# A chunked delta-rule attention: base level taken from SBUF, small scale work moved to GpSimd, another order of the inverse and of the first chunk

## What was changed

- The base level. Before, TensorE multiplied the matrix by an identity, which put its transpose into PSUM; VectorE copied the 2x2 blocks from there into V and transposed V into T0. Now VectorE copies the 2x2 blocks from the matrix in SBUF into T0 under a lower mask, and transposes T0 into V. ScalarE presets T0 with the identity in place of V's level 0.
- The squares. GpSimd folds the 48 squares of a row to 24 and then to 12; VectorE reduces 12 in place of 48 (chunk 0 goes as before).
- The coefficients. The two small products go from VectorE to GpSimd, except for chunk 0; `inverse` keeps the sum and the reciprocal on VectorE, and stands ahead of the two `start` calls in the body, where `coefs` stood behind them.
- The first chunk: the state buffers are zeroed on GpSimd and no longer on VectorE; half 0 starts its base level before half 1's matrix; the second root comes before the presets of E.

```diff
     j = np.arange(C)[None]
-    cols = [j == i, -1.0 * (j < i), j > i]
-    for s in [1] + LEVELS:
+    cols = [j == i, -1.0 * (j < i), j > i, (i // 2 == j // 2) & (j < i)]
+    for s in LEVELS:
         cols.append((i // (2 * s) == j // (2 * s)) & (j % (2 * s) >= s) & (i % (2 * s) < s))
...
     def mask(l): return cst[:, (3+l)*C:(4+l)*C].bitcast(U32).unsqueeze(1).to_broadcast([128, HP, C])
-    eye16 = sb("eye16", [128, C], F16); nid16 = sb("nid16", [128, 128], F16)
+    nid16 = sb("nid16", [128, 128], F16)
     kvraw = place("kvraw", [128, NBUF, 2, NP, D], Map.XT); kraw = kvraw[:, :, 0]; vraw = kvraw[:, :, 1]; beta = sb("beta", [128, NBUF, NP])
...
     gp_mm = sem2("gp_mm"); bank_read = sem2("bank_read"); a_done = sem2("a_done"); cm_done = sem("cm_done"); hi_done = sem2("hi_done"); lo_done = sem2("lo_done")
-    b_mm = sem2("b_mm"); v0_done = sem2("v0_done"); t0_done = sem("t0_done"); turn_done = sem2("turn_done")
+    v0_done = sem2("v0_done"); t0_done = sem("t0_done"); turn_done = sem2("turn_done")
     p_mm = sem2("p_mm"); v_done = sem2("v_done"); tt_mm = sem2("tt_mm"); t_mm = sem2("t_mm"); tt_cp = sem2("tt_cp"); t_cp = sem2("t_cp")
...
     def whole(q): return wide[:, q].rearrange("p u k c -> p (u k) c")
+
+    def coefs(eng, n, b):
+
+        eng.wait_ge(scale_step, 3 * n + 2)
+        eng.tensor_tensor(brinv[:], kinv[:], beta[:, b], ALU.mult).then_inc(scale_step, 1)
+        eng.wait_ge(scale_step, 3 * n + 3)
+        eng.tensor_tensor(coef[:, b], kinv[:], brinv[:], ALU.mult).then_inc(coef_done, 1)
 
...
             pool.tensor_tensor(ksq[:], kraw[:, b], kraw[:, b], ALU.mult).then_inc(ksq_done, 1)
+            if not I(n, 1):
+                for step in range(2):
+                    half = D >> step + 1
+                    pool.wait_ge(ksq_done, 3 * n - 1 + step)
+                    pool.tensor_tensor(ksq[:, :, 0:half], ksq[:, :, 0:half], ksq[:, :, half:2*half], ALU.add).then_inc(ksq_done, 1)
         def scales(n, b):
...
                 elif h == 1: pool.wait_ge(lo_done[0], n * 2 + 2)
-                elif left(n, 1): pool.wait_ge(ksq_done, n + 2)
+                elif left(n, 1): pool.wait_ge(ksq_done, 3 * n + 4)
                 else: pool.wait_ge(vn_done, n + 1)
...
         for h in range(2): low(0, 0, h)
+        pool.wait_ge(lo_done[1], 2)
+        coefs(pool, 1, 1)
         scales(1, 1)
+        for h in range(2):
+            pool.memset(US[h][:, 0], 0.0).then_inc(us_clear, 1)
         values(0, 0, 0)
         values(1, 1, 0)
+        for h in range(2):
+            pool.memset(US[h][:, 1:NBUF, 1], 0.0).then_inc(us_clear, 1)
         def body(n, b, rnd, par):
...
             if left(n, 2):
+                pool.wait_ge(lo_done[1], n * 2 + 4)
+                coefs(pool, n + 2, at(b, rnd, 2)[0])
                 scales(n + 2, at(b, rnd, 2)[0])
...
         act.wait_ge(const_in, 16)
-        for l in range(NL - 1):
+        for h in range(2): preset(T0[h][:])
+        for l in range(1, NL - 1):
             for h in range(2): preset(V[h][:, l])
...
         for h in range(2): preset(V[h][:, NL])
+        root(1)
         for h in range(2): preset(E[h][:])
-        root(1)
         def body(n, b, rnd, par):
...
         def square_sums(n):
-            dve.wait_ge(ksq_done, n + 1)
-            dve.tensor_reduce(kss[:], ksq[:], AX.X, ALU.add).then_inc(kss_done, 1)
-        def coefs(n, b):
+            dve.wait_ge(ksq_done, 1 if I(n, 1) else 3 * n + 1)
+            dve.tensor_reduce(kss[:], ksq[:, :, 0:D if I(n, 1) else D // 4], AX.X, ALU.add).then_inc(kss_done, 1)
+        def inverse(n):
 
...
             dve.reciprocal(kinv[:], norm[:, n % 2]).then_inc(scale_step, 1)
-            dve.wait_ge(scale_step, 3 * n + 2)
-            dve.tensor_tensor(brinv[:], kinv[:], beta[:, b], ALU.mult).then_inc(scale_step, 1)
-            dve.wait_ge(scale_step, 3 * n + 3)
-            dve.tensor_tensor(coef[:, b], kinv[:], brinv[:], ALU.mult).then_inc(coef_done, 1)
         def matrix(n, b, h, q):
...
 
-            dve.wait_ge(b_mm[h], n + 1)
+            dve.wait_ge(a_done[h], n * 2 + 2)
             if I(n, 1): dve.wait_ge(v_preset, 2)
-            dve.copy_predicated(V[h][:, 0], mask(0), whole(h)).then_inc(v0_done[h], 1)
+            dve.copy_predicated(T0[h][:], mask(0), nA[h][:]).then_inc(v0_done[h], 1)
             dve.wait_ge(v0_done[h], n + 1)
-            dve.transpose(T0[h][:], V[h][:, 0]).then_inc(t0_done, 1)
+            dve.transpose(V[h][:, 0], T0[h][:]).then_inc(t0_done, 1)
         def grow(n, l, h):
...
                 dve.tensor_tensor(US[h][home[g], (b + 1) % NBUF, g], split(chn[h][home[g], 0:HP*D], HP), US[h][home[g], b, g], ALU.add).then_inc(s_done[h], 1)
-        square_sums(0); coefs(0, 0)
+        square_sums(0); inverse(0); coefs(dve, 0, 0)
         dve.wait_ge(const_in, 16)
-        dve.tensor_copy(eye16[:], eye64).then_inc(const16, 1)
         for h in range(2):
             for q in range(2): matrix(0, 0, h, q)
-        dve.wait_ge(masks_in, 16)
-        for h in range(2): start(0, h)
+            if h == 0: dve.wait_ge(masks_in, 16)
+            start(0, h)
         square_sums(1)
...
             chain = not I(n, 1); more = left(n, 1)
-            if chain and I(n, 2): dve.wait_ge(us_clear, 4)
             for h in range(2):
...
                 grow(n, 0, h)
-            if not chain: coefs(1, 1)
-            elif more:
+                if not chain and h == 0: inverse(1)
+            if chain and more:
                 for q in range(2): matrix(n + 1, nb, 0, q)
...
             else: next(late)
+            if chain and I(n, 2): dve.wait_ge(us_clear, 4)
             if chain: state(m, bm, 0)
...
             for h in range(2): grow(n, 4, h)
-            if not chain:
-                for h in range(2):
-                    dve.memset(US[h][:, 0], 0.0).then_inc(us_clear, 1)
-                    dve.memset(US[h][GAP, 1:NBUF, 1], 0.0).then_inc(us_clear, 1)
+            if left(n, 2): inverse(n + 2)
             if more:
                 for h in range(2): start(n + 1, h)
-            if left(n, 2): coefs(n + 2, at(b, rnd, 2)[0])
             for h in range(2): residue(n, h)
...
             if h == 1: pe.wait_ge(bank_read[q], n * 4 + 2)
-            elif not I(n, 1): pe.wait_ge(v0_done[q], n)
+            elif not I(n, 1): pe.wait_ge(bank_read[q], n * 4)
             pe.nop(nofuse=True)
...
             mm.then_inc(gp_mm[q], 1)
-        def base(n, par, h):
-
-            pe.wait_ge(hi_done[h], n * 2 + 2)
-            pe.wait_ge(bank_read[h], n * 4 + 4)
-            pairs(whole(h), HL[h][par][:, 0], lambda u: eye16[:]).then_inc(b_mm[h], 1)
         def level_p(n, par, l, h):
...
             if l == 0:
-                pe.wait_ge(v0_done[h], n + 1)
+                pe.wait_ge(t0_done, 2 * n + h + 1)
+                pe.wait_ge(hi_done[h], n * 2 + 2)
                 pe.wait_ge(e_cp[h], n)
...
 
-            if I(n, 1): pe.wait_ge(const16, 2)
+            if I(n, 1): pe.wait_ge(const16, 1)
             pe.wait_ge(tt_cp[h], (n + 1) * NL)
...
             for q in range(2): gram(0, 0, 0, h, q)
-        pe.wait_ge(const16, 1)
-        for h in range(2): base(0, 0, h)
         def body(n, b, rnd, par):
...
             chain = not I(n, 1); more = left(n, 1)
-            if chain and I(n, 2): pe.wait_ge(us_clear, 4)
+            if chain and I(n, 2): pe.wait_ge(us_clear, 2)
             for h in range(2):
...
             level_p(n, par, 3, 1)
-            if more: base(n + 1, 1 - par, 0)
-            else: next(late)
+            if not more: next(late)
             level_t(n, 3, 0)
...
             level_t(n, 4, 0)
-            if more: base(n + 1, 1 - par, 1)
-            else: next(late)
+            if not more: next(late)
             level_t(n, 4, 1)
```

## The program it belongs to

```python
k_n = k / (np.linalg.norm(k, axis=-1, keepdims=True) + 1e-06)
state = np.zeros((B, H, D, D))            # 4, 8, 48, 48
for t in range(S):                        # 768
    y[:, :, t] = np.einsum('bhd,bhde->bhe', q[:, :, t], state)
    v_old = np.einsum('bhde,bhd->bhe', state, kt)
    state = state + bt[:, :, :, None] * np.einsum('bhd,bhe->bhde', kt, vt - v_old)
...
return _moe2_ref(x=_moe_ref(x=x, **moe_kwargs), **moe2_kwargs)
```

## Baseline

| | |
|---|---|
| median of 3 runs | 1117.38 us (1113.5 to 1120.48) |
| the profiled execution | 1108.77 us, span 1107.0 us |
| busy over the span | PE 1042.2 (94%), DVE 620.9 (56%), ACT 406.6 (37%), POOL 385.3 (35%) |
| busy from 93 to 117 us of the span | PE 22.71, DVE 23.21, ACT 14.24, POOL 9.51 of 24.00 us |
| granted clock of TensorE, 0 to 22, 22 to 45, 45 to 69, 69 to 93 us | 1.00, 0.80, 0.83, 1.00 |

### Its profile

How to read it: one execution, slowest core, us unless ns; L and a number is a source line. 1 busy time by engine, 2 the same in 40 slices (tenths; PEclk the granted TensorE clock), 3 DMA queues, 4 the chain that set the end, 5 groups by cost and what they waited for, 6 DMA issues and landing times.

```text
span 1107.0 us, 29061 instructions
## 1 busy us (share of the span) xinstructions
PE 1042.2 (94%) x12592; PEld 930.2 (84%) x12592; DVE 620.9 (56%) x1144; ACT 406.6 (37%) x680; POOL 385.3 (35%) x322
## 2 busy tenths in 40 slices
PE   5799999999899999999999999999969999999996
PEld 5688888888788788888888888887959998999995
DVE  7899999999855525426235245253524455444521
ACT  4456655555644422222213213222322333323310
POOL 7334434432321321421422422324333444344521
PEclk9799999999989999999999999999979999999998
DMA  7133333333325103000100000000043552345100
GB/s 200 52 83 83 90 83 88 92 95 93 108 70 157 54 13 143 22 8 29 29 29 8 22 29 1 1 29 1 22 174 115 164 160 88 95 139 165 53 16 27
DMA packets 41831, 81.12 MB, mean 73 GB/s; under 512 B 9455, under 2 KB 29695, under 8 KB 41688
## 3 DMA queue, kind: packets, MB, share of 16 engines
q1 hardware_dynamic: 36840, 68.62, 20.8%
q0 software_dynamic: 4864, 10.65, 3.4%
HBM read 65.07 MB, written 15.58 MB: 73 GB/s over the span
## 4 chain that ended last, share of the span: by engine, by line
PE 77%; DVE 14%; issue 4%; DMA 2%; ACT 1%; POOL 1%; SPq 1%; DVEq 0%; POOLq 0%
PE gps L1113 12%; PE vps L1113 12%; PE ops L1210 12%; PE vps L1220 12%; PE ops L1129 11%; DVE V L349 3%; PE gps L449 3%; DVE KQ L337 2%; PE ops L525 2%; PE ops L1150 2%; PE vps L435 2%; DVE T L354 2%; PE vps L439 2%; PE ops L435 1%; PE ops L499 1%
## 5 line engine op out<-in xcount | busy, mean ns | idle before, releaser
L819 POOL TENSOR_TENSOR hl<-hf,hh 128x512 fp32r<-128x512 f32 x62 | 81.0, 1306 | 267.7 <-ACT hh L897 267.7
L1113 PE MATMUL gps<-XT,WG 128*128 128x512 f32 x648 | 162.7, 396 | 1.6 <-POOL XT L808 1.6
L1113 PE MATMUL vps<-XT,WG 128*128 128x512 f32 x648 | 159.0, 390 | 0.2 <-DVE xt L946 0.2
L1113 PEld LDWEIGHTS vps<-XT,WG 128*128 128x128 f32 x648 | 121.6, 188 | 25.7 <-DVE hf L1039 0.6
L1113 PEld LDWEIGHTS gps<-XT,WG 128*128 128x128 f32 x648 | 119.6, 188 | 24.8 <-POOL XT L808 1.7
L1035 DVE TENSOR_TENSOR gs<-gps,sig 128x512 f32<-128x512 f32 x72 | 49.7, 691 | 149.6 <-ACT sig L890 149.6
L258 ACT ACTIVATE Tt<-vps 128x512 f16<-128x512 f32 x120 | 71.4, 596 | 124.6 <-PE vps L435 121.6
L1094 DVE SCALAR_TENSOR_TENSOR h2l<-vps,h2h 128x480 fp32r<-128x480 f32 x64 | 42.0, 657 | 111.6 <-ACT h2h L929 111.6
L1129 PE MATMUL ops<-WO,hh 128*128 128x400 f32 x480 | 97.9, 346 | 2.7 <-POOL hl L819 2.7
L1129 PEld LDWEIGHTS ops<-WO,hh 128*128 128x128 f32 x480 | 87.9, 188 | 8.5 <-POOL hl L819 4.0
L929 ACT ACTIVATE h2h<-vps 128x480 fp32r<-128x480 f32 x64 | 36.4, 569 | 155.3 <-PE vps L1220 155.3
(11 more groups left out here) (178 smaller groups left out, 2041.8 us busy)
## 6 DMA issues: line engine op xcount, KB each, us to landing
raw<-in_w_experts SPq DMA_DIRECT2D x32, 768.0 KB, 6.0
kvraw<-in_k SPq DMA_DIRECT2D x24, 192.0 KB, 2.4
kvraw<-in_v SPq DMA_DIRECT2D x24, 192.0 KB, 2.4
x<-Y SPq DMA_DIRECT2D x48, 96.0 KB, 2.3
xr<-x SPq DMA_DIRECT2D x24, 192.0 KB, 2.4
KQ<-in_k_feat SPq DMA_DIRECT2D x22, 192.0 KB, 3.0
KQ<-in_q_feat SPq DMA_DIRECT2D x22, 192.0 KB, 3.4
x<-yo SPq DMA_DIRECT2D x5, 768.0 KB, 3.5
```

What stands on the lines that cost most here:

```text
L819: pool.tensor_tensor(low(n), hf[:, f % 2], high(n), ALU.subtract).then_inc(hl_done, 1)
L1113: mm = pe.matmul(out, WG[:, f // 4, 2 * lo + which, k*512+(f%4)*128:k*512+(f%4+1)*128], X[:, par, k], start=(k == 0 and i == 0), stop=(k = ...
```

## Forecast, written ahead of the run

VectorE was taken to bound the chunks, busy 23.21 of 24.00 us. About 12 us more over nine chunks, less 4.5 in the first, gave about 7.5 more: 1125 us, 8 times in 10 between 1109 and 1137.

## Timing with the edit

The edit cost 1.8% of the run time.

The changed kernel took 1137.65 us (median of 4 runs, 1130.25 to 1138.29); the kernel before, in the runs beside it and those shown above, 1118.93 us. The ratio is 1.018, with a 95% interval of 1.0132 to 1.0227. It is slower by 18.7 us, about two and a half times the 7.5 us that were forecast.

A forecast was written before the change was run, and what follows sets the result against it.

The forecast's parts named there:

- TensorE's clock: TensorE's granted clock over the chunks; the forecast sum had no term for a change in it.
- The wait for the root: End of each chunk: VectorE, with the inverse ahead of the base steps, stands about 1.7 us until ScalarE gives the root.
- a root that is ready: Strongest opposite case: root ready when VectorE asks, 1101 us; faster by over 1% was given 0.13.
- a chunk grows by 1.3 us: Chunk end: residues begin near 96.4 us instead of 95.05, 1.3 us more a chunk.
- The term for the base steps: After root and inverse in each chunk: two base steps take 2.68 us less perhaps 0.1 for reading SBUF.
- the 12 that were forecast: Nine chunks at 1.3 us more each, about 12 us added.
- The first chunk was forecast to gain 4.5 us: First chunk: clearing off VectorE and earlier base step, less the wait for the root, together 4.5 us less.
- The clearing of 4.27 us: First chunk, between 37.62 and 41.89 us: clearing leaves VectorE, 4.27 us gained before the wait takes back about 1.7.
- the earlier base step: First chunk: base step, at 15.63 us before, comes earlier; worth an estimated 2 us.
- the shorter reduction: Each chunk on VectorE: most of the 0.93 us reduction goes, but lies before the root wait and is lost in it.
- this case: VectorE not waiting for the root: shorter reduction and moved coefficient products save about 1 us a chunk.
- GpSimd's folds fall into its idle time: GpSimd in the chunks, 9.51 of 24.00 us busy: the added folds fit its idle time.

## Looking back

### Why the prediction was right in kind and too small in size

The forecast was 1125 us, with 1109 to 1137 as its range and a change within 1% as the likeliest; 1137.65 us were measured. The direction and the wait that stands behind it were right. The step that failed most is that TensorE's clock was put at nothing; the base steps and the first chunk were each mis-sized as well.

The main cause is the place of the inverse. In program order it now stands ahead of the two base steps and needs a root that ScalarE takes behind its copies of level 4, so VectorE stands still, 1.64 us in most chunks, in a time that the base steps had filled. Putting that one line back, with all else as changed, took the kernel from 1137.65 to 1100.66 us, from 1.8% above the kernel before to 1.1% below it; moving only that line in the kernel before took that one from 1113.97 to 1132.85 us, 1.6%. Of the 2.9 points, 1.06 went when only GpSimd's spreading was held back until the base steps were done (1121.23 us, 0.7% above the kernel before); the 1.84 that are left are about what the line costs in the kernel before. These are differences of ratios, each good to about half a point.

- **The wait for the root, forecast at 1.7 us a chunk, was right.** It measured 1.64 us in most chunks and up to 2.25 us. With the root taken a few instructions earlier on ScalarE and the inverse left ahead, the wait vanished and the kernel took 1105.36 us; for a root that is ready the forecast had named 1101 us.

- **The forecast that a chunk grows by 1.3 us at an unchanged clock failed on the size of one term.** At the full clock the one such chunk took 25.71 us after; the chunk of before from which the forecast was worked out took 23.84, so 1.87 us more (1.44 over the average of before's eight chunks at the full clock). The term for the base steps was set at 2.68 us less 0.1 for reading SBUF; from the first base copy at 98.81 to the residue at 102.15 us it measured 3.34. The copy of half 1 took 1.37 us in place of 0.63, because the coefficients now reach GpSimd while VectorE still copies: GpSimd's spreading began 0.22 us ahead of the copy. With the spreading held back until the base steps were done, the copy took 0.65 us and a chunk at the full clock 25.01 us, 1.17 us more than before, close to the 1.3; its base steps took 2.62 us, so that reading SBUF saved 0.06 of the 0.1. The Trainium skill, in "SBUF — State Buffer", section "Who interferes with whom", says that a VectorE instruction with two SBUF inputs and a GpSimd instruction that reads SBUF exclude each other, and that the later one waits until the other ends. The trace agrees: the new copy reads mask and matrix from SBUF; the first of the two spreading instructions took 1.04 us, and the second, which was issued while the copy ran, 1.49. In the kernel before with only the order changed the copy still took its matrix from PSUM, ran beside the same spreading, and neither was longer than alone (0.68 and 0.65 us, and 2.04).

- **The clock was no term of the sum at all, and it was the larger part of the loss in the trace.** From the residue of chunk 0 to that of chunk 9 the changed kernel took 253.53 us, before 220.01. Nine chunks of 25.71 us would make 231.4, which is 11.4 of these 33.5 us and about the 12 that were forecast; the other 22.1 lie in the eight chunks where the granted clock was 0.50 for a time, each time from about the end of a pause on, in which TensorE had stood 1.5 to 2.1 us for the residue. Those chunks took 27.7 to 30.8 us; before, only the first of the nine had such a time, which cost 2.0. The delay that VectorE suffers is passed to TensorE, and comes back as slower products. The trace is no exception: over all executions the mean granted clock of the whole span was 0.956 to 0.964 in the changed kernel, 0.962 to 0.969 in the kernel before with only the order changed, 0.974 to 0.986 in the two kernels in which VectorE did not wait for the root, and 0.969 to 0.983 in 19 executions of the kernel before. Both kernels in which VectorE did not wait for the root kept a granted clock of 1.00 from 45 to 285 us, though TensorE had lost the base products there as well. In the kernel before with only the order changed it fell, to 0.73 over one stretch of 24 us, though the base products were still there. The Trainium skill, in "TensorE: Matmul & The Clock Gate", section "What's actually happening", has it that the clock is low unless activity keeps it up; the trace agrees in eight of nine pauses, as 0.50 follows the standing. Why the ninth was not followed by it stays open.

- **The first chunk was forecast to gain 4.5 us and gained 1.0.** The clearing of 4.27 us left VectorE as said, and the wait for the root cost 1.3 us there, and the inverse behind it 0.38. The term that failed is the earlier base step, set at 2 us gained: VectorE came to the end of its level copies at 39.29 us, 1.67 us later than before (37.62). Half 0 began 3.2 us earlier, but it now stands ahead of the matrix of half 1 and waits for the masks to land, so that half 1's base copy moved by only 0.25 us (16.99 to 16.74), and the level copy behind it waits 0.62 us for a preset by ScalarE. Beside the work that GpSimd took over, VectorE's negated identity took 1.87 us in place of 0.89, and the base copy of half 1 for the next chunk 1.37 in place of 0.65. How the 1.67 us divide among these was not tried.

- **That the shorter reduction would be lost in the wait fits the trace, but no run tried it alone.** With the inverse put back, part of it is lost as well: VectorE reaches level 4 earlier and then stands up to 0.93 us for its product. Its busy time in a chunk fell by 0.82 us, from 23.05 to 22.23; over the same nine chunks that kernel took 23.75 us a chunk (213.77 / 9) against 24.45 of before, 0.7 us less, and 0.5 less without the first chunk, in which the kernel before was at the lower clock. About 1 us had been forecast for this case.

- **That GpSimd's folds fall into its idle time is borne out**: the kernel with the inverse put back keeps them all, has GpSimd busy about 11.5 us in a chunk of 24, and neither VectorE nor TensorE waits for it there; it is 1.1% faster than the kernel before. What did cost was not the folds but the spreading, where it met the base copy.

### What to carry to other kernels

Before moving an instruction up in an engine's program order, look up when its input is made: an in-order engine waits there, and the work that had filled the time comes after. Making the input earlier mends it as well as moving the instruction back (1105.36 and 1100.66 us here). A short wait on one engine is to be followed to the engine that it starves; where that is TensorE, a pause of two microseconds can cost several more at half clock. Work that is moved to GpSimd, or operands moved from PSUM to SBUF, are to be checked for what runs beside them on VectorE.

### What the runs showed of the hardware

- Two engines hold each other up on SBUF: the predicated copy of 128x512 with mask and data in SBUF took 0.63 to 0.69 us alone and 1.37 us when GpSimd's spreading had begun just ahead of it; that spreading took 2.49 us in place of 2.04. With the data in PSUM the copy took 0.65 to 0.68 us beside the same spreading, and the spreading 2.04.
- The same happens to the negated identity, 128x128 from SBUF: 1.87 us beside GpSimd's clearing of the state buffers, 0.89 before. It reads a single operand from SBUF, so two are not needed for this.
- With a pause of TensorE of 1.5 to 2.1 us in each chunk, eight of nine chunks had a time at the lower clock level, after the pause at 101 us for about 6 us, after the one that ends at 184.13 us for about 13. After the pause of 1.92 us that ends at 158.42 us the clock stayed at 1.00. What sets that one apart was not tried and stays open.
- With pauses of 0.65 to 1.25 us, in the kernel with the spreading held back, the granted clock was below 1.00 in five of nine chunks, and below 0.90 in two. A fall followed the pause of 0.65 us and none the one of 1.21 us that ends at 71.51 us, and with the inverse put back none a pause of 1.32 us that ends at 170.01 us: the length of the one pause does not tell.
- In the first 30 us the view shows a granted clock of 1.00 for the changed kernel, while eight products of 128x64 take 0.61 us there, as they do at 0.50 later on (0.41 at 1.00). The column is not to be trusted there; the argument above goes by chunks from 45 us on.
